# A first copy moved from DMA to ScalarE, ScalarE's normalise moved ahead of the exponential, and expert products regrouped

**Trace summary.** The page is one execution under the profiler, slowest core; times in us unless marked ns, Lnnn a source line. Parts: engine busy times, 40 slices in busy tenths (PEclk is TensorE's granted clock), DMA queues, the critical chain, the costliest instruction groups (busy, mean ns, idle before and its releaser), DMA issues.

```text
span 1168.6 us, 20521 instructions
## 1 busy us (share of the span) xinstructions
PE 1114.5 (95%) x6856; PEld 1007.6 (86%) x6857; DVE 521.1 (45%) x1173; ACT 415.3 (36%) x819; POOL 342.7 (29%) x346
## 2 busy tenths in 40 slices
PE   4999999999999939999999999999999999999996
PEld 4999999999999927888888888898989989898995
DVE  5777777777777672232222323360322214031110
ACT  3776777767777621121111112330211102021110
POOL 1222222200000019588769995000101010010000
PEclk9999999999999959999999999999999999999998
DMA  8222232222231417946355545000101010010000
GB/s 233 55 62 51 51 74 67 61 51 51 71 71 39 156 45 253 342 144 232 127 197 180 185 147 171 35 21 19 37 10 45 1 36 18 18 36 9 19 1 27
DMA packets 101921, 100.65 MB, mean 86 GB/s; under 512 B 62784, under 2 KB 72000, under 8 KB 101376
## 3 DMA queue, kind: packets, MB, share of 16 engines
q1 hardware_dynamic: 88896, 71.31, 20.2%
q0 software_dynamic: 4880, 16.00, 4.4%
q10 hardware_dynamic: 8112, 12.89, 3.5%
HBM read 73.43 MB, written 22.03 MB: 82 GB/s over the span
## 4 chain that ended last, share of the span: by engine, by line
PE 90%; DVE 2%; issue 2%; ACT 2%; POOL 0%; DVEq 0%
PE pvo L669 13%; PE ptr L656 6%; PE scores L907 6%; PE scores L909 6%; PE scores L908 6%; PE scores L821 4%; PE ptr L821 4%; PE scores L823 4%; PE ptr L823 4%; PE scores L822 4%; PE ptr L822 4%; PE scores L646 3%; PE scores L647 3%; PE bankx L821 3%; PE pvo L821 3%; PE bankx L823 3%
## 5 line engine op out<-in xcount | busy, mean ns | idle before, releaser
L669 PE MATMUL pvo<-v_raw,pT 128*128 128x64 f32 (+1 forms) x1440 | 184.1, 275 | 8.0 <-ACT x_pair L970 7.3
L669 PEld LDWEIGHTS pvo<-v_raw,pT 128*128 128x128 f32 x1440 | 172.2, 192 | 21.2 <-issue 19.5
L1146 DVE SCALAR_TENSOR_TENSOR p_sb<-scores,thr,e_sb 128x576 f32<-128x576 f32 x144 | 117.8, 818 | 75.0 <-ACT e_sb L945 72.7
L1109 ACT ACTIVATE hTc<-scores 128x384 fp32r<-128x384 f32 x96 | 46.7, 491 | 253.6 <-PE scores L909 248.4
L907 PE MATMUL scores<-xnT,w_hl 128*128 128x384 f32 x384 | 129.4, 337 | 0.0
L908 PE MATMUL scores<-xnT,w_hl 128*128 128x384 f32 x384 | 129.3, 337 | 0.0
L909 PE MATMUL scores<-xnT,w_hl 128*128 128x384 f32 x384 | 129.3, 337 | 0.0
L552 POOL TENSOR_TENSOR w_hl<-w_raw,w_hl 128x4096 fp32r<-128x4096 f32 x14 | 126.7, 9052 | 1.1
L945 ACT ACTIVATE e_sb<-scores,negm 128x576 f32<-128x576 f32 x144 | 106.9, 742 | 55.2 <-DVE negm L1137 52.5
L488 POOL TENSOR_TENSOR thr<-neg_tau,negm 128x1 f32<-128x1 f32 x144 | 27.3, 190 | 331.4 <-DVE negm L1137 331.4
L622 POOL DMA_INDIRECT out<-xm x18 | 17.7, 983 | 361.0 <-DVE xm L1445 361.0
(11 more groups left out here) (211 smaller groups left out, 2094.3 us busy)
## 6 DMA issues: line engine op xcount, KB each, us to landing
w_raw<-in_moe_w SPq DMA_DIRECT2D x16, 2048.0 KB, 9.4
w_raw<-in_moe_w_ch SPq DMA_DIRECT2D x4, 2048.0 KB, 9.0
y_sorted<-y_sb ACTq DMA_DIRECT2D x25, 256.5 KB, 3.4
x_sorted<-ring SPq DMA_DIRECT2D x23, 256.0 KB, 5.7
xg<-x_sorted ACTq DMA_DIRECT2D x23, 256.0 KB, 5.8
q1T<-q1T SPq DMA_DIRECT2D x32, 144.0 KB, 2.4
q_raw<-in_q SPq DMA_DIRECT2D x32, 128.0 KB, 2.4
v_raw<-in_v SPq DMA_DIRECT2D x32, 128.0 KB, 2.4
```

Source lines behind the costliest of these rows:

```text
L669: mm = pe.matmul(pvo[:, 0:width], pT[:, (par + i) % 2, c, :], v_raw[:, par, c, heads, :].rearrange("p h d -> p (h d)"), start=(c == 0), st ...
L1146: dve.scalar_tensor_tensor(p_sb[:, i % 3, 0:S].rearrange("p (a c) -> p a c", **two), scores[:, (par + i) % 2, :, 0:HALF], thr[:, m:m + 1], ...
```

**Starting point.**

| | before |
|---|---|
| time, median of 3 | 1170.28 us |
| profiled execution, its own time | 1170.34 us |
| its span | 1168.6 us |
| TensorE matmuls (PE) busy | 1114.5 us, 95% |
| VectorE (DVE) busy | 521.1 us, 45% |
| ScalarE (ACT) busy | 415.3 us, 36% |
| GpSimd (POOL) busy | 342.7 us, 29% |
| chain that ended last | PE 90%, DVE 2%, issue 2%, ACT 2% |

**Task.**

```python
scores = scale * q @ k.T                            # 4 x 8 heads, 576 x 64
scores = where(scores >= rowmax - tau, scores, -1e9)
attn = softmax(scores); x = attn @ v                # rows of 512
logits = x @ w_gate; local = sigmoid(x @ w_local)
e = argmax(logits) if s == 0 or local < 0.5 else previous row's e
y = softmax(logits)[e] * (relu(x @ w1[e]) @ w2[e])  # 512 -> 1024 -> 512
xn = (y - mean) / sqrt(var + 1e-6) * g_ln
out = y + relu(xn @ w_ch1) @ w_ch2                  # 512 -> 2048 -> 512
```

**Patch.** The first pair's second copy of the queries is done by ScalarE instead of DMA, and its first loads wait for fewer memsets. ScalarE's normalise is moved one step earlier, ahead of the exponential, in the steps where the next pair's parts are taken. TensorE's products of the experts are put in another order, with the wait for the low part behind those of the high part. A wait for small weights moves to the end of the first pair.

```diff
-        def load_heads(eng, src, dst, hp, par):
+        def load_heads(eng, src, dst, hp, par, zeroes=0):
 
             pair = src[bass.ds(hp * 2, 2), :, :]
             for h in range(2):
                 eng.dma_start(dst[:, par, 0:NJ - 1, h, :],
                               pair[h, 0:BODY, :].rearrange("(j p) d -> p j d", p=P)).then_inc(s_qk[par], 16)
+            ge(eng, s_zero, zeroes)
             eng.dma_start(dst[0:TAIL, par, NJ - 1, :, :],
                           pair[:, BODY:S, :].rearrange("h p d -> p h d")).then_inc(s_qk[par], 16)
...
+            load_heads(sp, q_h, q_raw, 0, 0, 1)
+            sp.dma_start(tau_sb[:, :], tau.unsqueeze(0).broadcast_to([P, 1])).then_inc(s_tau, 16)
             sp.wait_ge(s_zero, 3)
-            load_heads(sp, q_h, q_raw, 0, 0)
-            sp.dma_start(tau_sb[:, :], tau.unsqueeze(0).broadcast_to([P, 1])).then_inc(s_tau, 16)
...
-            second_copy(0, 0)
             load_expert(0, 0)
...
                 if i == 0:
                     pe.wait_ge(s_xfree, (hp + 1) * len(PREP))
-                    pe.wait_ge(s_dup[par], (hp // 2 + 1) * 32)
+                    if isinstance(hp, int) and hp == 0:
+                        pe.wait_ge(s_first, 2)
+                    elif par == 0:
+                        pe.wait_ge(s_dup[0], (hp // 2) * 32)
+                    else:
+                        pe.wait_ge(s_dup[1], (hp // 2 + 1) * 32)
...
             score_tile(0, 0, 0)
-            pe.wait_ge(s_small, 48)
...
+                    if not has_prev and i == 7:
+                        pe.wait_ge(s_small, 48)
...
                 pe.wait_ge(m_xth, t + 1)
-                pe.wait_ge(m_xtl, t + 1)
                 for half in range(2):
                     ge(pe, m_relu[half], t)
-                    for c in range(KC):
-                        a = c * FE + half * BANK
-                        mm = product(scores[:, 0, half, :], xT[par][:, 0, c, :], xT[par][:, 1, c, :],
-                                     w_hl[:, slot, 0, a:a + BANK], w_hl[:, slot, 1, a:a + BANK], c == 0, c == KC - 1)
+                    o, at = scores[:, 0, half, :], [c * FE + half * BANK for c in range(KC)]
+                    for c, a in enumerate(at):
+                        pe.matmul(o, xT[par][:, 0, c, :], w_hl[:, slot, 0, a:a + BANK], start=(c == 0), stop=False)
+                        pe.matmul(o, xT[par][:, 0, c, :], w_hl[:, slot, 1, a:a + BANK], start=False, stop=False)
+                    if half == 0:
+                        pe.wait_ge(m_xtl, t + 1)
+                    for c, a in enumerate(at):
+                        mm = pe.matmul(o, xT[par][:, 1, c, :], w_hl[:, slot, 0, a:a + BANK], start=False, stop=(c == KC - 1))
                     mm.then_inc(m_h, 1)
...
                 pe.wait_ge(m_hth, t * 2 + 2)
+                ge(pe, m_y, t)
+                at = [HS + c * D for c in range(FEC)]
+                for c, a in enumerate(at):
+                    pe.matmul(ptr[:, 1, :], hT[:, 0, c, :], w_hl[:, slot, 0, a:a + D], start=(c == 0), stop=False)
+                    pe.matmul(ptr[:, 1, :], hT[:, 0, c, :], w_hl[:, slot, 1, a:a + D], start=False, stop=False)
                 pe.wait_ge(m_htl, t * 2 + 2)
-                ge(pe, m_y, t)
-                for c in range(FEC):
-                    a = HS + c * D
-                    mm = product(ptr[:, 1, :], hT[:, 0, c, :], hT[:, 1, c, :],
-                                 w_hl[:, slot, 0, a:a + D], w_hl[:, slot, 1, a:a + D], c == 0, c == FEC - 1)
+                for c, a in enumerate(at):
+                    mm = pe.matmul(ptr[:, 1, :], hT[:, 1, c, :], w_hl[:, slot, 0, a:a + D], start=False, stop=(c == FEC - 1))
                 mm.then_inc(m_done, 1)
...
-            act.wait_ge(s_zero, 2)
-            load_heads(act, k_h, k_raw, 0, 0)
+            load_heads(act, k_h, k_raw, 0, 0, 2)
...
                     high(0, use, 0, first_bank[use], h)
+            act.wait_ge(s_xhi, HI_STEPS)
+            act.copy(q1T[B_ROWS, 0, 0:S], q1T[A_ROWS, 0, 0:S]).then_inc(s_first, 1)
+            act.copy(q1T[A_ROWS, 0, TAIL_B:], q1T[B_ROWS, 0, TAIL_B:]).then_inc(s_first, 1)
+
+            LONG_STEPS = (SLOT["k"] + 1, SLOT["q"] + 1, SLOT["tails"])
 
             def step(hp, par, has_tiles, has_prev, has_prep):
                 for i in range(NT):
-                    if has_prev if i < 3 else has_tiles:
+                    taken = has_prep and i - 1 in LONG_STEPS
+                    if not taken and (has_prev if i < 3 else has_tiles):
                         normalise(*back(hp, i, par, 3))
                     if has_prev if i < 1 else has_tiles:
                         take_transposes(*back(hp, i, par, 1))
                     for use in PREP:
                         if has_prep and i == SLOT[use] + 1:
                             high(hp + 1, use, 1 - par, bankx, 1)
+                    if has_prep and i in LONG_STEPS and (has_prev if i < 2 else has_tiles):
+                        normalise(*back(hp, i, par, 2))
                     if has_tiles and i < NT - 1:
                         exp_tile(hp, i + 1, par)
```

More of the change, by code:

```diff
@@ L237, in build @@
         s_dup = [sem("s_dup0"), sem("s_dup1")]
+        s_first = sem("s_first")
         s_xfree = sem("s_xfree")
```

**Outcome.** The kernel now needs 0.92% less time.

| | before | after |
|---|---|---|
| time, median of 5 | 1170.35 us (1170.18 to 1171.83) | 1159.33 us (1158.32 to 1164.09) |
| ratio, 95% interval | | 0.9908 (0.9886 to 0.9929) |
| profiled execution, its own time | 1170.34 us | 1159.33 us |
| its span | 1168.6 us | 1157.6 us |
| PE busy | 1114.5 us, 95% | 1110.5 us, 96% |

What follows compares the result with a forecast made beforehand. TensorE, busy for 95% of the span, was taken to set the end. Removing its waits was to win 4.6 + 6.3 + 2.3 = 13.2 us, giving 1157.3 us, between 1154.5 and 1163.

Steps and rivals of the forecast that it cites:

- second term: Attention: the value product's waits for ScalarE's normalise, 7.3 us in all, mostly won back by moving it earlier, about 6.3 us.
- the third, for the experts: Experts: waits of 2.5 and 0.9 us for low parts hide behind products needing the high part alone, about 2.3 us won.
- The first pair: Start: ScalarE copies replace a DMA, scores start 4.3 us earlier; earlier first loads add about 0.3 us.
- The way to the other side: Attention: later exponential makes TensorE wait for the mask, 13 us lost against about 7 won, about 1176 us; chance slower 0.03.
- the rival's price for one move: Attention, way to the other side: three delays of 0.31 us in each of 14 pairs cost 13 us; chance slower 0.03.
- these waits hide behind products that need the high part alone: Experts: low-part waits of 2.5 and 0.9 us hide, except the first tile's wait for the high part; about 2.3 us won.

**Why the prediction was right.**

The prediction was 1157.3 us, 13.2 us less by its terms; measured were 1159.33 us, 11.0 us less than the kernel before on the same chip. The main cause is as forecast: waits of TensorE were taken away, one at the start (4.4 us) and two in each pair of attention (6.3 us in all). The size of the second term is partly luck, and the third, for the experts, came almost to nothing.

**The first pair.** The forecast: ScalarE's copies replace a DMA that TensorE had waited for, 4.6 us. Measured: the first score starts at 11.98 instead of 16.39 us, 4.4 us. With this part alone the kernel took 1166.62 us beside 1170.94 us, 4.3 us less. The two copies were put at 1.4 us and took 1.34 us; the earlier loads were put at 0.3 us, and the pieces that the copies wait for ended 0.21 us earlier.

**Attention.** The forecast: TensorE waits twice per pair for ScalarE to free the bank of the value product (0.23 and 0.27 us as the trace of before charges them); moved ahead of the exponential, the normalise frees it earlier, 6.3 us in all. Measured: 6.3 us in the two traces, and 6.7 us with the order alone (1164.26 us beside 1170.94 us). That it is these two waits is shown by the halves: with the normalise moved only in the two steps behind which TensorE was seen to wait the kernel also took 1164.26 us, and the pairs came 24.1 instead of 24.6 us apart; moved only in the third step, where no wait was charged, it took 1173.33 us, a loss.

That the 0.5 us per pair equal the 0.23 and 0.27 us charged is partly luck. Behind the two products the pair was 0.76 us ahead (its transposes start 16.95 instead of 17.71 us into it), half as much again as the rows had charged; further on it lost part of this to other waits, so that pairs of 24.24 and 23.92 us alternate where they took 24.56 and 24.60 us. The forecast took the 7.3 us that the rows charge less about 1 us for the later exponential; what the rows left out and what was lost again nearly cancel.

**The way to the other side.** The forecast named it: a later exponential lengthens the loop of mask, maximum and exponential, to 1176 us. A later exponential was seen where the normalise is moved and its input is not there. With the third step alone the normalise waited 0.99 us for the value product, the exponential behind it came 0.45 us later than before, and the kernel was 2.4 us slower (the rival's price for one move, 0.31 us in each of 14 pairs, would be 4.3 us); how the one leads to the other is not shown. With the other two steps moved as well, the value product comes earlier, the wait for it is 0.48 us, and the exponential is only 0.05 us later (2.35 instead of 2.30 us after the one before it):

```profile
121.16 0.73 ACT L956 ACTIVATE e_sb<-scores,negm 128x576 f32<-128x576 f32 x1
...
123.15 0.32 ACT L981 ACTIVATE x_pair<-pvo,rinv 128x64 f32<-128x64 f32 x1 [0.48 <-PE pvo L675]
...
123.51 0.74 ACT L956 ACTIVATE e_sb<-scores,negm 128x576 f32<-128x576 f32 x1
```

With ScalarE's order alone the kernel took 1164.26 us with all three moves as with two: the third neither gains nor costs anything on top of them.

**The experts: the term that was mis-sized.** The forecast took the waits for the low parts, 3.4 us by the rows, and expected 2.3 us of them back. The traces give 0.3 us. The first product did start 0.82 us earlier; but tile 0's hidden transposes followed 8.03 us behind it, where before it was 7.53 us, and the next tile's first product, free of its wait for the low part, now came behind 1.22 us of idleness, charged to issue (to nothing that the profile shows), where the wait for the low part had been 0.71 us. The last tile's second product waited 0.6 us in the same way instead of 0.9 us. The step that failed is "these waits hide behind products that need the high part alone": at these two places the products were held up by something else too, which the row of before did not name because the low part came last there. At tile 1 it also held longer than it can have held before: the product came 2.39 us behind the start of the hidden transposes, where it had come 1.88 us behind them; why it held longer is not shown. With TensorE's loop entered two tiles later the gap ahead of tile 1 fell to 0.42 us; with the expert numbers also read into registers early it was gone, so was the one in the last tile, and the kernel took 1156.46 us (median; its slowest run, 1157.05 us, was below the fastest of the change as it stands, 1158.32 us). From tile 0's hidden transposes to the last block its trace was 2.0 us shorter than that of the kernel before (304.79 and 306.82 us), and all of it lies at these two places: tile 1's first product came 1.03 instead of 1.88 us behind the hidden transposes, the last tile's second product 0.41 instead of 1.58 us behind the transposes ahead of it. The gain that the term had looked for in this stretch is there once nothing else holds the products.

The Trainium skill, "Runtime: NRT & Kernel Launch", section "Instruction fetch mechanics", says that a taken branch to code outside the fetched window breaks the sequential prefetch and costs a fetch. The fall from 1.22 to 0.42 us when the loop's entry was moved would fit that if the entry takes such a branch; no run here shows the branch or the fetch.

The 0.5 us that tile 0 took longer can't be put down to the new order: in four other kernels with the old order of products the same stretch took from 7.61 to 8.89 us. It goes with TensorE's clock, which in this stretch rises from the lower level of 1.2 GHz to 2.4 GHz: the granted clock averaged 0.53 over the first 3.5 us before and 0.55 over the first 4.8 us after, and at the lower level a product of 0.39 us takes 0.63 us. So much of the 0.82 us by which the products started earlier was spent at the lower clock.

What stays open: the idle time that the matmuls' row of the value product lost, 3.0 us in the whole change and 1.6 us with the two moves alone, is far below the 6.3 to 6.7 us won. New waits for the bank are charged later in the pair (0.17 and 0.21 us in every other pair of the whole change, 0.32 to 0.36 us in the pairs of mid attention with the two moves), but the pair is shorter all the same, and what sets its length then is not shown. The idle time of that product's weight loads comes nearer in the two faster kernels: 21.2 us before, 15.4 us after, 15.6 us with the two moves; in the kernel that was 2.4 us slower it rose by 3.2 us to 24.4 us, and the matmuls' idle time by 2.5 us to 10.5 us. The Trainium skill, "Perfetto Trace Analysis", section "Identifying the Most-Contended Engine", says that the matmuls' busy share is a poor measure of how near TensorE is to its limit, since pipelined matmuls look smaller in a trace, and names the busy share of the weight loads as one of two to take instead. That share does not show the gain here either (172.2 us busy before and 172.8 us after for this product); the page says nothing of idle times.

**What to carry to other kernels.**

A wait that a row charges to one releaser is not yet a gain: ask what would release the instruction next, such as a register read or the entry into a loop behind an earlier wait, before counting it. The charge is no upper bound either: measure from start to start as well. Moving work ahead on an in-order engine pays where its input is there already, and costs what it waits where it isn't. Where a bank is handed between two engines, count the waits per period and follow the period to its end: 0.23 and 0.27 us charged per pair were worth 0.76 us at their place and 0.5 us of 24.6 us at the end of the pair.

**What the runs showed of the hardware.**

Entering a loop and reading a register on TensorE's side are not free where they come right behind a wait: 0.8 and 0.4 us here at tile 1, and 0.6 us at the last tile, while in the steady loop the rows charge no such wait. Within one execution the granted clock can fall for a while in full work: it was 0.50, the lower level, from 89 to 95 us in the profiled execution with ScalarE's order alone, after TensorE had been busy for all of the 3 us before. One pair there took 27.2 us (its logits at 86.61 and the next pair's at 113.77 us) instead of 24.1 us, which is most of what set that execution at 1167.49 us apart from the median of 1164.26 us. The same idle time need not have the same effect on the clock: in the last tile, behind 0.98 and 0.66 us of idleness, it fell to 0.50 with TensorE's loop entered two tiles later, and behind 0.98 and 0.63 us it stayed at 1.00 in the change as it stands.
